# Moving the inversion of the softmax sums one step earlier in VectorE's order

## The diff under test

VectorE's list of work for a pair is reordered: the inversion of the previous pair's row sums (six waits, an addition of epsilon, a wait for it, a reciprocal) comes right after the maximum of D and before the last lows (M1) of the previous pair; before, it came after the lows of L0. What is computed stays the same, and the inversion of the last pair stays behind the loop.

```diff
@@ -414,13 +414,12 @@
                 back = not is_first(p)
                 row_max("D", p, b)
                 if back:
+                    invert(p - 1, 1 - b)
                     low("M1", p - 1, 1 - b)
                 if has(p + 1):
                     high_q(p + 1, 1 - b)
                 row_max("C", p, b)
                 low("L0", p, b)
-                if back:
-                    invert(p - 1, 1 - b)
                 row_max("L1", p, b)
                 low("M0", p, b)
                 if has(p + 1):
```

## What the kernel has to compute

```python
# batch 4, heads 8, sequence 576, head size 64; mask by blocks of 64
scores = (q @ k.T) / sqrt(64);  scores = where(block_i >= block_j, scores, -1e9)
attn = exp(scores - max(scores));  attn = attn / (sum(attn) + 1e-9)
x = (attn @ v).transpose(0, 2, 1, 3).reshape(2304, 512)
x = solu_ffn(x)            # h = x @ w_in, h * softmax(h), layer norm, @ w_out
out = moe2(x)              # 8 experts, one chosen per token, relu between w1 and w2
```

## The kernel as it stood

| | before |
|---|---|
| median of 3 runs | 830.97 us (828.3 to 831.09) |
| profiled execution | 828.27 us, its span 826.4 us |
| PE busy, whole span | 733.5 us (89%) |
| DVE busy, whole span | 484.8 us (59%) |
| ACT busy, whole span | 383.2 us (46%) |
| POOL busy, whole span | 240.8 us (29%) |
| 0 to 264 us (attention): PE, DVE, ACT, POOL busy | 221.45, 204.70, 181.93, 142.12 us |

### Profiler output for the unedited kernel

One profiled execution on the slowest core, in us unless ns is written; L12 is line 12 of the kernel. 1 busy time (PEld: TensorE's weight loads), 2 busy tenths in 40 slices (PEclk: granted clock), 3 DMA queues, 4 the chain that ended last, 5 costly groups with the idle time before them and its releaser, 6 DMA issues. The chain is left out here.

```text
span 826.4 us, 15691 instructions
## 1 busy us (share of the span) xinstructions
PE 733.5 (89%) x4201; PEld 603.7 (73%) x4202; DVE 484.8 (59%) x1137; ACT 383.2 (46%) x822; POOL 240.8 (29%) x241
## 2 busy tenths in 40 slices
PE   3889899898997899999999997199999989999982
PEld 2677777777776688888888875078888878887871
DVE  3788888888883676676757564635431156253413
ACT  3667778778772223232322432145432255354335
POOL 0655646656555221322222242001100001010102
PEclk9999999999998999999999999599999999999996
DMA  6463554635500030000000022557161058071610
GB/s 156 108 151 87 134 123 91 157 94 121 136 17 9 8 97 32 26 13 26 22 16 26 13 77 78 173 211 269 56 226 52 26 180 306 29 256 41 233 35 9
DMA packets 33956, 80.97 MB, mean 98 GB/s; under 512 B 4785, under 2 KB 8881, under 8 KB 33905
## 3 DMA queue, kind: packets, MB, share of 16 engines
q1 hardware_dynamic: 29808, 69.58, 29.4%
q0 software_dynamic: 3520, 9.74, 3.1%
q10 hardware_dynamic: 576, 1.06, 0.4%
HBM read 68.51 MB, written 13.69 MB: 99 GB/s over the span
## 5 line engine op out<-in xcount | busy, mean ns | idle before, releaser
L1319 POOL DMA_INDIRECT out<-moe_y,moe_token x25 | 29.1, 1166 | 274.0 <-ACT moe_y L1348 273.5
L293 ACT CAST att_pt_hi<-att_t_ps 128x512 fp32r<-128x512 f32 (+2 forms) x128 | 58.0, 479 | 52.7 <-PE att_t_ps L504 49.4
L1405 DVE TENSOR_TENSOR moe_ht_lo<-moe_ht_ps,moe_ht_hi 128x1024 fp32r<-128x1024 f32 x25 | 30.6, 1222 | 87.9 <-ACT moe_ht_hi L1342 87.9
L374 DVE TENSOR_REDUCE att_neg_max<-att_s_ps 128x1 f32<-128x512 f32 (+3 forms) x112 | 57.0, 532 | 37.8 <-PE att_s_ps L480 22.1
L1486 PE MATMUL moe_h_ps<-w_hi,moe_x_hi 128*128 x168 | 69.0, 411 | 4.7 <-DVE moe_x_lo L1401 2.2
L485 PE MATMUL att_s_ps<-att_k_hi,att_q_st 128*128 128x512 f32 (+3 forms) x128 | 51.1, 399 | 22.8 <-DVE att_k_lo L390 12.4
L1518 PE MATMUL moe_y_ps<-w_hi,moe_ht_hi 128*128 x168 | 68.2, 406 | 2.2 <-DVE moe_ht_lo L1405 2.2
L381 DVE TENSOR_TENSOR att_pt_lo<-att_t_ps,att_pt_hi 128x512 fp32r<-128x512 f32 (+2 forms) x128 | 67.3, 546 | 1.8 <-ACT att_pt_hi L293 1.4
L226 POOL TENSOR_TENSOR att_q_st<-att_q_raw,att_q_st 64x1152 fp32r<-64x1152 f32 x15 | 39.9, 2662 | 96.6 <-DVE att_q_st L386 96.6
L1486 PE MATMUL moe_h_ps<-w_lo,moe_x_hi 128*128 x168 | 66.9, 398 | 0.0
L1486 PE MATMUL moe_h_ps<-w_hi,moe_x_lo 128*128 x168 | 66.8, 397 | 0.0
(11 more groups left out here) (235 smaller groups left out, 1955.2 us busy)
## 6 DMA issues: line engine op xcount, KB each, us to landing
w_raw<-in_w SPq DMA_DIRECT2D x64, 512.0 KB, 5.9
att_k_raw<-in_kT SPq DMA_DIRECT2D x32, 288.0 KB, 4.7
att_q_raw<-in_qT SPq DMA_DIRECT2D x32, 288.0 KB, 4.4
moe_x_row<-routed SPq DMA_DIRECT2D x25, 258.0 KB, 3.2
att_v_raw<-in_v SPq DMA_DIRECT2D x32, 160.0 KB, 3.4
att_w_raw<-in_w_in SPq DMA_DIRECT2D x8, 256.0 KB, 4.0
att_w_raw<-in_w_out SPq DMA_DIRECT2D x8, 256.0 KB, 3.8
routed<-ffn_padding SPq DMA_DIRECT2D x4, 258.0 KB, 4.5
```

The source lines that it names most:

```text
L293: done = nc.scalar.copy(dst(pt_hi), src)
L374: done = v.tensor_reduce(neg_max[:, b, c:c + 1], score[u][:, c0:c0 + min(P * (i + 1), SEQ)], AX_X, ALU.max, negate=True)
L1319: g.indirect_dma_start(out, bass.IndirectOffsetOnAxis(ap=token[:, k:k + 1], axis=0), y[:, k % 2], None, bounds_check=TOKENS - 1, oob_is_er ...
L1405: v.tensor_tensor(ht_lo[:, :], ht_ps[:, :], ht_hi[:, :].bitcast(F32), ALU.subtract).then_inc(ht_lo_ready, 1)
```

## Forecast, written ahead of the run

Attention's loop through VectorE and TensorE sets the pace: at most 1.47 us per pair, less 0.25 and up to 0.4, leaves 0.8 to 1.2; about 14 pairs give 11 to 17 us, from 830.97 to 817 us, range 811 to 824.

## On the chip

Faster: a run takes 1.3% less time than it did.

The changed kernel takes 819.68 us (median of 4 runs, 814.53 to 821.59); the kernel before, with one more run, 830.6 us (828.3 to 831.09). The ratio is 0.9868, 95% interval 0.9837 to 0.9898: faster by 1.3%, 10.9 us. The forecast was 817 us.

A forecast was written before the change was run, and what follows sets the result against it.

The forecast's parts named there:

- the collision: VectorE's epsilon addition, held off by GpSimd's subtraction of the queries; in the new place, inversion some 0.4 us instead of 1.9.
- the two gaps of TensorE: TensorE's idle times per pair, 0.71 us and 0.76 us in attention; at most 1.47 us per pair to win.
- The cost of the later lows: Previous pair's last lows come 0.4 us later in attention; TensorE's wait for them was priced at 0.25 us.
- TensorE's second gap: TensorE's 0.76 us idle per pair until VectorE has finished the lows of D; at most that was to be won.
- the lows of D: VectorE work in attention that TensorE waits for; VectorE was to reach it about 1.4 us sooner.
- GpSimd's widening: GpSimd work in attention, moved back 0.4 us to end near 205.5 us, costing TensorE's transposes up to 0.4 us.
- the first gap: TensorE's 0.71 us idle per pair until VectorE has finished the rest of the keys; at most that was to be won.
- the stages behind: Stages after attention, bounded by their own work; they should pass attention's gain on.

## Afterwards

### Why the prediction was right, and which term was mis-sized

**The main cause.** In the kernel before, VectorE's addition of epsilon to 9 sums per partition was held until GpSimd's subtraction of the queries had ended, 1.66 us for 0.16 us of work, in the middle of the work that TensorE waits for. The change runs the inversion before VectorE's copy of the queries, and that copy is what releases the subtraction; the addition then takes 0.163 us, and a pair of heads 14.10 us instead of 14.88. The prediction read the collision from the two ends that coincide (201.84 and 201.86 us), and two runs bear it out from either side. With the inversion moved by one place only, so that it starts nearer the subtraction's start, the addition took 2.26 us and the kernel 835.6 us, against 828.7 us for the kernel before. With the old order and the addition written as a reduction, it took 0.163 us beside the running subtraction and the kernel 815.23 us. The trace of the kernel before says the same: 14 of its 16 additions took 1.65 to 1.73 us, and the two short ones, of 0.16 us (244.53 and 254.49 us), are those behind the last of the 15 subtractions, which starts at 228.99 us. Neither the place in the order nor the work of the inversion made the cost.

The Trainium skill, page "SBUF — State Buffer", section "Who interferes with whom", says that VectorE and GpSimd share a pair of SBUF ports as an exclusive lock for a whole instruction, that `tensor_scalar` can enter a mode that takes it, and that `tensor_reduce` on this chip never does. The traces agree: 1.66 and 2.26 us for the one form, 0.163 us for the other.

**The direction and the two gaps of TensorE.** The prediction gave TensorE at most its two idle times of a pair, 0.71 us before the scores of the next pair and 0.76 us before the transposes of the inverted sums. The first went entirely: the scores lost their wait, and the stretch up to them became 0.93 us shorter. That is more than 0.71, because the bar of the matmuls ahead of them is drawn past the start of what follows: those transposes have a bar of 0.62 us, and with nothing to wait for the scores now start 0.38 us after them, not 0.62. The hidden 0.24 us and the 0.71 make 0.95. An idle time read off such bars was here a lower bound of what the wait cost.

**The cost of the later lows.** For the last lows of the pair before, which now come behind the inversion, the prediction charged 0.25 us. Measured were 0.27 us: the products that need them start 1.93 us after the maximum of D instead of 1.66. Right.

**The mis-sized term: TensorE's second gap.** The prediction let VectorE reach the lows of D 1.4 us sooner, so that the 0.76 us before the transposes of the inverted sums would close but for the widening: TensorE ready near 205.1 us in the profile before, which is 8.1 us after the maximum of D, and GpSimd's widening done near 205.5, which is 8.5 us after it, so up to 0.4 us lost. The widening was sized rightly. It ends 8.45 us after the maximum of D (195.11 less 186.66), and with the widening put ahead of GpSimd's copy of the values the transposes start 8.23 us after the maximum instead of 8.51, and the pair takes 13.80 us instead of 14.10: it cost 0.3 us.

The lows of D were not. They end 8.08 us after the maximum of D, before 9.16: 1.08 us sooner, not 1.4. VectorE got ahead of TensorE. It now idles 0.45 us before the row maximum of L1 (0.43 to 0.46 us in each of the 13 full periods; before, it did not wait there), for scores that TensorE finishes 3.97 us after the maximum of D, before 3.67, since the later lows of the pair before delay it. So TensorE, free for the transposes 7.74 us after the maximum (the mask matmul at 194.36 us plus the 0.04 after which another matmul follows it, less 186.66), idles 0.60 us, about half of it for the lows of D and half for the widening. The second gap gave 0.14 us where the prediction's sum left at least 0.36. The net was 0.78 us per pair, just below the 0.8 to 1.2 forecast. That it came so near is in part luck: the first gap gave 0.22 us more than its bar, which the prediction did not foresee either.

GpSimd's own chain became no shorter. Its subtraction starts 2.44 us after the maximum of D, before 2.17, so 0.27 us later and not the 0.4 forecast, and from there to the widening's end it took 6.00 us before and 6.01 after. In both, one GpSimd operation was stretched while VectorE computed the rest of the keys: before, the widening (1.74 us, alone 0.61), now the copy of the values ahead of it (1.59 us, alone 0.46).

**From a pair to the whole.** Thirteen full periods give 10.15 us (193.47 less 183.32). By the first matmul of the feed-forward stage the changed kernel's profile is 12.4 us ahead (249.1 us against 261.5), the rest coming from the first pairs. The prediction said that the stages behind would pass the gain on; by the end of the feed-forward products the profile is only 9.3 us ahead (502.3 against 511.6), and 9.2 at the end. In that stretch TensorE was granted a lower clock: 0.50 of full speed (1.2 of 2.4 GHz) from 494 to 498 us, where the kernel before had 1.00. The windows of the kernel before and of the changed one, at the same place of the program and the last line narrower (columns: window, its length, busy time of PE, PEld, DVE, ACT and POOL with instructions, granted clock, DMA share, GB/s):

```profile
502.00:508.00 6.00, 4.55 (x25) 3.48 (x24) 1.44 (x13) 1.74 (x5) 1.04 (x1) 1.00 0.23 90
508.00:514.00 6.00, 4.66 (x23) 3.20 (x22) 1.00 (x9) 1.34 (x3) 0.96 (x1) 1.00 0.13 47
```

```profile
490.00:496.00 6.00, 4.55 (x20) 3.50 (x19) 1.25 (x10) 1.79 (x5) 1.04 (x1) 0.76 0.13 50
496.00:502.00 6.00, 6.00 (x21) 4.49 (x20) 1.00 (x9) 0.08 (x1) 0.82 (x1) 0.67 0.01 3
...
494.00:498.00 4.00, 4.00 (x10) 3.16 (x11) 1.57 (x12) 0.60 (x3) 0.00 (x0) 0.50 0.01 2
```

The longest matmul of the second product there took 774 ns, before 478. Ahead of the fall TensorE was busy for 1.22 and 1.33 of 2 us (490 to 494 us); in the kernel before it was busy for 1.22 and 1.32 at the same place (502 to 506 us), and the clock stayed. Over the seven profiled executions, the time from the feed-forward stage's first matmul to its last product is 249.4 and 250.1 us in the two slower kernels and 251.8 to 253.2 us in the five executions of faster ones. Why the clock fell there was not tested, and so few executions show a tendency only.

So the measured 10.9 us fall short of the forecast 14 in two places. At the end of attention the profiles are 12.4 us apart: 1.6 us are missing there already. The other 1.5 us are lost behind attention, and that this is the clock's doing is not shown: executions of one kernel differ in their mean granted clock as well (0.967 to 0.975 before, 0.964 to 0.975 after), and at the same mean clock the gain is about the same as between the medians. At 0.975 the kernel before took 825.0 to 825.35 us and the changed one 814.53; at 0.967 they took 829.7 to 830.3 us and 818.5 to 819.0.

**What was not settled.** What takes back part of the gain behind attention, and whether the clock's fall belongs to the shorter attention; and how much of the 0.3 us per pair that the widening holds back reaches the whole time, where 2.8 us were measured.

### What to carry to other kernels

A tiny VectorE instruction whose duration is many times its work, and whose end coincides with the end of a GpSimd instruction, may be held by it, as it was here: look for the coincidence, and for the short samples (160 ns here, two of 16) that show its own cost. Cure it by moving it out of GpSimd's interval or by giving it a form that is not held, which here won 13.5 us against 10.9 and left the order alone (1.06 us per pair against 0.78; the intervals of the two ratios overlap). A move in the order must clear the interval altogether; here half a move made the hold longer, 2.26 us instead of 1.66, and the kernel slower.

### What the runs showed of the hardware that was not expected

VectorE's reciprocal over the same 9 columns took 0.21 us while GpSimd's subtraction ran, as it does without it: it was not held, so the addition alone carried the whole cost.

The hold works in the other direction too. While VectorE computed the rest of the keys (1.35 to 1.48 us, two inputs in SBUF), whichever GpSimd copy came up beside it was stretched by 1.1 to 1.2 us: the widening in the kernel before (1.74 us), the copy of the values in the changed one (1.59), the widening again when it was put first (1.81), and the copy of the weights (1.74, alone 0.61) where the inversion was moved by one place only. This is read from the coincidence in the traces; no run took the keys' computation away or rewrote it. Reordering GpSimd's work only chose which operation paid. The same section of the Trainium skill's page "SBUF — State Buffer" says that a VectorE instruction with two SBUF inputs contends with a GpSimd instruction that reads SBUF; these rows agree.
